# Column maxima of k on VectorE alone, the first k on two queues, and another order at the last output block

### What does this kernel compute?

```python
q_s = softmax(q, axis=channels);  k_s = softmax(k, axis=tokens)
kv  = einsum('bhsd,bhse->bhde', k_s, v)
x   = einsum('bhsd,bhde->bhse', q_s, kv)      # heads side by side: 2304 x 512
y   = softplus(x @ w_in)  @ w_out
out = elu(y @ w_in2)      @ w_out2
```

### What was edited?

It has three parts. First, for units 4 to 15 the two TensorE transposes go. VectorE turns the 96 x 128 partial maxima in blocks of 32 x 32, reduces each block along its rows, moves the parts of the three groups of 32 partitions beside each other with six reductions over one element, reduces over the three, and turns the result, broadcast along 32 columns, back into a row on 96 partitions. All this stands two steps after the unit's begin, where the second reduction stood one step after it. Second, the first unit's k and q are each loaded half by SyncE and half by ScalarE, k first; before, SyncE loaded k and ScalarE q. Third, in the last down-projection step the high products of the third block come after the low products of the first two; the last low part of g is made by VectorE and not GpSimd; ScalarE copies the first and the third block, VectorE the second; and the third block is stored in two halves by two queues.

```diff
+        k_part = k_max[:, 0:12].rearrange("p (a b) -> p a b", a=3)
+        k_top = k_max[:, 12:16]
...
-            load_k(0)
+            sp.dma_start(kb[0][:, :, 0, :], k[0, 0].rearrange("(p j) d -> p j d", j=J)).then_inc(k_in[0], 16)
+            sp.dma_start(qb[0][:, :, 0, :], q[0, 0, 0:MAIN].rearrange("(p j) d -> p j d", j=QJ)).then_inc(q_in[0], 16)
...
+            rows = [runs(LAST_TILE, m)[0][0] for m in range(3)]
+            sp.wait_ge(act_evac, 2 * LAST_TILE + 1)
+            sp.dma_start(rows[0], ostage[:, 0, :]).then_inc(out_done[0], 16)
+            sp.wait_ge(dve_evac, dve_before(LAST_TILE) + 1)
+            sp.dma_start(rows[1], ostage[:, 1, :]).then_inc(out_done[1], 16)
+            sp.wait_ge(act_evac, 2 * LAST_TILE + 2)
+            sp.dma_start(rows[2][:, C // 2:C], ostage[:, 2, C // 2:C]).then_inc(out_done[2], 16)
...
-                    g_low(g * FB + f, size(g))
+                    if g < LAST_TILE or f < FB - 1:
+                        g_low(g * FB + f, size(g))
...
-            for h in (0, 1):
-                src = q[0, h, 0:MAIN].rearrange("(p j) d -> p j d", j=QJ)
-                act.dma_start(qb[0][:, :, h, :], src).then_inc(q_in[0], 16)
+            act.dma_start(kb[0][:, :, 1, :], k[0, 1].rearrange("(p j) d -> p j d", j=J)).then_inc(k_in[0], 16)
+            act.dma_start(qb[0][:, :, 1, :], q[0, 1, 0:MAIN].rearrange("(p j) d -> p j d", j=QJ)).then_inc(q_in[0], 16)
...
-            out_copy(2 * TILES - 1)
-            act.wait_ge(act_evac, 4 * TILES)
-            for rows, c in runs(2 * TILES - 1, 1):
-                act.dma_start(rows, ostage[c:c + rows.shape[0], 1, :]).then_inc(out_done[1], 16)
+            act.wait_ge(out_done[0], stored(LAST_TILE, 0))
+            act.wait_ge(y_ready, y_before(LAST_TILE) + 1)
+            nc.scalar.copy(ostage[:, 0, :], y_bank[0]).then_inc(act_evac, 1)
+            act.wait_ge(out_done[2], stored(LAST_TILE, 2))
+            act.wait_ge(g_used, FB * (LAST_TILE + 1))
+            nc.scalar.copy(ostage[:, 2, :], y_bank[2]).then_inc(act_evac, 1)
+            act.wait_ge(act_evac, 2 * (LAST_TILE + 1))
+            act.dma_start(runs(LAST_TILE, 2)[0][0][:, 0:C // 2], ostage[:, 2, 0:C // 2]).then_inc(out_done[2], 16)
...
             def k_maximum_whole(u):
-                dve.wait_ge(kT_done, u + 1)
-                after_all(dve, bc_done, u)
-                nc.vector.reduce_max(k_stat[:, 0:1], u_bank[0][:, 0:SP], AX.X).then_inc(cmax_done, 1)
+                n = u - PAIRS
+                dve.wait_ge(kmax_done, n + 1)
+                if n:
+                    dve.wait_ge(xT_done, act_copied(u - 1))
+                else:
+                    dve.wait_ge(g_done, PAIRS)
+                nc.vector.transpose(max_row(u), k_max[:]).then_inc(kflip_done, 1)
+                dve.wait_ge(kflip_done, n + 1)
+                nc.vector.reduce_max(k_part[:, 0, :], max_row(u).rearrange("p (b i) -> p b i", b=4),
+                                     AX.X).then_inc(kpart_done, 1)
+                dve.wait_ge(kpart_done, n + 1)
+                for i in (1, 2):
+                    for a in range(3):
+                        other = (a + i) % 3
+                        nc.vector.reduce_max(k_part[32 * a:32 * (a + 1), i, :],
+                                             k_part[32 * other:32 * (other + 1), 0, :].rearrange("p (b o) -> p b o", o=1),
+                                             AX.X).then_inc(kmove_done, 1)
+                dve.wait_ge(kmove_done, 6 * (n + 1))
+                nc.vector.reduce_max(k_top, k_part.rearrange("p a b -> p b a"), AX.X).then_inc(cmax_done, 1)
+
+            def k_maximum_row(u):
+                dve.wait_ge(cmax_done, u + 1)
+                nc.vector.transpose(max_row(u).rearrange("p (b i) -> p b i", b=4),
+                                    k_top.rearrange("p (b o) -> p b o", o=1).to_broadcast([SP, 4, 32])).then_inc(bc_done, 1)
...
-                        if f == at + 1:
-                            k_maximum_whole(u)
                         if f == at + 2:
                             q_sums(u)
+                            k_maximum_whole(u)
                             q_factors(u)
+                            k_maximum_row(u)
                             k_subtract(u)
...
-            out_copy(2 * TILES - 1)
+            n, t = FB * (LAST_TILE + 1) - 1, size(LAST_TILE)
+            dve.wait_ge(g_done, n + 1)
+            dve.wait_ge(glo_done, n)
+            nc.vector.tensor_tensor(g_lo[:, n % 2, 0:t], fold[:, n % 2, 0:t], g_hi[:, n % 2, 0:t].bitcast(F32),
+                                    ALU.subtract).then_inc(glo_done, 1)
+            dve.wait_ge(out_done[1], stored(LAST_TILE, 1))
+            dve.wait_ge(y_ready, y_before(LAST_TILE) + 2)
+            nc.vector.tensor_copy(ostage[:, 1, :], y_bank[1]).then_inc(dve_evac, 1)
...
-            def k_max_transpose(u):
-                pe.wait_ge(kmax_done, u - PAIRS + 1)
-                if u > PAIRS:
-                    pe.wait_ge(xT_done, act_copied(u - 1))
-                else:
-                    pe.wait_ge(g_done, PAIRS)
-                nc.tensor.transpose(u_bank[0][:, 0:SP], k_max[:], ident[0:SP, 0:SP]).then_inc(kT_done, 1)
...
-                    high(m)
+                    if n < FB * (LAST_TILE + 1) - 1 or m < mb - 1:
+                        high(m)
                 pe.wait_ge(glo_done, n + 1)
                 for m in range(mb):
+                    if n == FB * (LAST_TILE + 1) - 1 and m == mb - 1:
+                        high(m)
                     last = low(m)
...
-                        if f == at + 2:
-                            k_max_broadcast(u)
...
-                        if f == at + 1:
-                            k_max_transpose(u)
```

More of the change, by code:

```diff
@@ L38, in build @@
     TILES = len(SIZES)
+    LAST_TILE = 2 * TILES - 1
+    assert SIZES[-1] == 3 * P
     STARTS = [sum(SIZES[:i]) for i in range(TILES)]
@@ L192, in build @@
         kmax_done, kT_done, cmax_done = sem("kmax_done"), sem("kT_done"), sem("cmax_done")
+        kflip_done, kpart_done, kmove_done = sem("kflip_done"), sem("kpart_done"), sem("kmove_done")
         bc_done, ksub_done, kexp_done = sem("bc_done"), sem("ksub_done"), sem("kexp_done")
@@ L365, in _ @@
                 load_piece(1, i)
-            for g in range(TILES, 2 * TILES):
+            for g in range(TILES, 2 * TILES - 1):
                 for m in range(blocks(g)):
-                    if g == 2 * TILES - 1 and m == 1:
-                        continue
                     if m < 2:
@@ L375, in _ @@
                         sp.dma_start(rows, ostage[c:c + rows.shape[0], m, :]).then_inc(out_done[m], 16)
+            rows = [runs(LAST_TILE, m)[0][0] for m in range(3)]
[5 more added lines that the diff above has]
+            sp.dma_start(rows[2][:, C // 2:C], ostage[:, 2, C // 2:C]).then_inc(out_done[2], 16)
             for m in range(4):
-                sp.wait_ge(out_done[m], stored(2 * TILES, m))
+                sp.wait_ge(out_done[m], stored(2 * TILES, m) + (16 if m == 2 else 0))
         @block.gpsimd
@@ L625, in k_maximum @@
                 dve.wait_ge(k_in[home(u)], 32 * nth(u))
-                after_all(dve, kT_done, u)
                 nc.vector.reduce_max(k_max[:].rearrange("p (h d) -> p h d", h=2),
```

### What does the profiler show before the change?

One profiled execution on the slowest core, in us unless ns is written; L12 is line 12 of the kernel. 1 busy time (PEld: TensorE's weight loads), 2 busy tenths in 40 slices (PEclk: granted clock), 3 DMA queues, 4 the chain that ended last, 5 costly groups with the idle time before them and its releaser, 6 DMA issues.

```text
span 855.3 us, 11348 instructions
## 1 busy us (share of the span) xinstructions
PE 846.4 (99%) x4470; PEld 723.6 (85%) x4470; DVE 331.9 (39%) x574; ACT 338.3 (40%) x610; POOL 308.0 (36%) x273
## 2 busy tenths in 40 slices
PE   8999999999999999999999999999999999999998
PEld 7787777877777779999998888888888888999996
DVE  5554575445644453233224222422242224223222
ACT  4856545344534444334666222322232223223221
POOL 4987633232223222222788322222222222222221
PEclk9999999999999999999999999999999999999999
DMA  9982101012111100001443000100010001001000
GB/s 193 268 223 56 41 1 40 17 29 52 27 41 41 41 1 1 1 1 50 123 125 97 0 1 1 50 0 1 1 49 1 1 1 50 0 1 38 1 1 37
DMA packets 68787, 36.37 MB, mean 43 GB/s; under 512 B 58240, under 2 KB 58240, under 8 KB 68736
## 3 DMA queue, kind: packets, MB, share of 16 engines
q1 hardware_dynamic: 67536, 35.14, 16.1%
q10 hardware_dynamic: 1200, 0.52, 0.2%
HBM read 30.93 MB, written 4.72 MB: 42 GB/s over the span
## 4 chain that ended last, share of the span: by engine, by line
PE 97%; ACT 1%; DMA 0%; DVE 0%; issue 0%; SPq 0%; DVEq 0%
PE h L915 30%; PE y L933 16%; PE y L950 15%; PE h L920 15%; PE y L954 8%; PE y L937 7%; PE u L856 1%; PE u L841 1%; PE h L900 1%; PE u L900 1%; DMA xy<-in_k_dram 0%; PE u L876 0%; PE y L866 0%; PE y L856 0%; PE h L801 0%; PE y L809 0%
## 5 line engine op out<-in xcount | busy, mean ns | idle before, releaser
L407 POOL TENSOR_TENSOR g_lo<-fold,g_hi 128x512 fp32r<-128x512 f32 (+1 forms) x160 | 188.9, 1181 | 468.1 <-DVE fold L731 286.1
L915 PE MATMUL h<-x_hi,w_hi 128*128 128x512 f32 (+1 forms) x464 | 171.8, 370 | 0.0
L915 PE MATMUL h<-x_hi,w_lo 128*128 128x512 f32 (+1 forms) x464 | 170.9, 368 | 0.0
L728 DVE SCALAR_TENSOR_TENSOR g_hi<-fold,h 128x512 fp32r<-128x512 f32 (+1 forms) x80 | 50.8, 634 | 267.7 <-PE y L954 233.7
L525 ACT ACTIVATE fold<-h 128x512 f32<-128x512 f32 (+1 forms) x80 | 44.4, 555 | 260.7 <-PE h L920 260.7
L920 PE MATMUL h<-x_lo,w_hi 128*128 128x512 f32 (+1 forms) x464 | 113.8, 367 | 0.0
L515 ACT ACTIVATE fold<-h 128x512 f32<-128x512 f32 (+1 forms) x78 | 43.2, 554 | 164.0 <-PE h L920 163.4
L718 DVE SCALAR_TENSOR_TENSOR g_hi<-h,fold 128x512 fp32r<-128x512 f32 (+1 forms) x78 | 49.5, 635 | 131.3 <-PE y L937 108.8
L915 PEld LDWEIGHTS h<-x_hi,w_hi 128*128 128x128 f32 x464 | 87.2, 188 | 11.6
L915 PEld LDWEIGHTS h<-x_hi,w_lo 128*128 128x128 f32 x464 | 87.3, 188 | 11.1
L920 PEld LDWEIGHTS h<-x_lo,w_hi 128*128 128x128 f32 x464 | 85.1, 188 | 10.7
(11 more groups left out here) (131 smaller groups left out, 1231.9 us busy)
## 6 DMA issues: line engine op xcount, KB each, us to landing
w_raw<-in_moe_w_in_dram SPq DMA_DIRECT2D x24, 256.0 KB, 4.1
w_raw<-in_moe_w_out_dram SPq DMA_DIRECT2D x24, 256.0 KB, 3.7
out_dram<-ubuf SPq DMA_DIRECT2D x15, 256.0 KB, 2.8
ubuf<-in_k_dram SPq DMA_DIRECT2D x20, 144.0 KB, 3.0
ubuf<-in_v_dram SPq DMA_DIRECT2D x20, 144.0 KB, 3.3
ubuf<-in_q_dram SPq DMA_DIRECT2D x20, 128.0 KB, 2.9
early<-in_moe_w_in_dram SPq DMA_DIRECT2D x8, 256.0 KB, 3.9
early<-in_moe_w_out_dram SPq DMA_DIRECT2D x8, 256.0 KB, 5.4
```

Source lines behind the costliest of these rows:

```text
L407: nc.gpsimd.tensor_tensor(g_lo[:, n % 2, 0:t], fold[:, n % 2, 0:t], g_hi[:, n % 2, 0:t].bitcast(F32), ALU.subtract).then_inc(glo_done, 1)
L728: nc.vector.scalar_tensor_tensor(out=g_hi[:, n % 2, 0:t], in0=a, scalar=-1.0, in1=h, op0=ALU.add, op1=ALU.max).then_inc(ghi_done, 1)
L915: nc.tensor.matmul(hidden_bank(n)[:, 0:t], w(f // 4, kk)[:, f_cols(f)], x_hi[:, kk, 0:t], start=(kk == 0 and w is w_in_hi), stop=False)
```

### How long did it take before?

| | |
|---|---|
| median of 3 runs (lowest, highest) | 858.22 us (858.03, 858.27) |
| the profiled execution, its span | 857.41 us, 855.3 us |
| granted TensorE clock, mean | 0.999 |
| TensorE busy (weight loads, which overlap) | 846.4 us, 99% (723.6 us) |
| VectorE, ScalarE, GpSimd busy | 331.9, 338.3, 308.0 us |
| the chain that ended last | PE 97%, ACT 1% |

### Faster or slower?

The kernel now needs 0.65% less time.

The kernel after takes 852.67 us (median of four runs, 852.57 to 853.78) against 858.16 us before (858.03 to 858.27): 5.5 us less, ratio 0.9935 with a 95% interval of 0.9919 to 0.9951. The prediction was 855.0 us with a range of 853.3 to 856.7.

What follows compares the result with a forecast made beforehand. The prediction took TensorE to bound the kernel where the change acts and summed 2.5 us (transposes), 0.2 (start) and 0.5 (end) to 3.2 us less: 855.0 us, range 853.3 to 856.7.

Steps and rivals of the forecast that it cites:

- The mechanism: Units of batches 1 to 3: TensorE, busy 99% of the span, bounds the kernel; what leaves its queue shortens the end.
- the price of the transposes on TensorE: Twelve units: transpose of the maxima about 0.12 us, broadcast about 0.09; 12 x 0.21 = 2.5 us saved.
- VectorE's longer chain: Twelve units: it delays the exponential of k and g, TensorE stalls 0.5 us each, 6 us, giving 861; slower: chance 0.05.
- The end: Last block's copy moves from VectorE (0.69) to ScalarE (0.53 each), other blocks leave earlier, less in flight: 0.5 us saved.
- The start: First k on two queues: most of TensorE's 0.36 us wait goes, later q loads keep the old order; 0.2 us saved.

### Why the prediction had the direction right and the size too small

**The main cause.** The 5.5 us come for the greater part from two small fp32 transposes per unit that left TensorE's full queue in each of twelve units, and from a wait that left with them: in the traces 3.4 and 0.9 us, less 0.3 of new stalls. Moved to VectorE alone, with the start and the end left as they were, the kernel took 854.09 us against 858.25, 4.2 us less. In the two traces the stretch of these units is 4.05 us shorter, and the lead of the kernel after does not change from there to the last matmul.

**The mechanism was right.** The forecast held that TensorE bounds this stretch and that what leaves its queue shortens the end. Two idle transposes per unit put back on TensorE, with nobody waiting for them, brought back 4.1 us (856.74 against 852.67; 4.4 when each is set against the kernel before of its own series). In the trace 3.4 us of this are the transposes and 0.5 us is one wait for VectorE behind a late load.

**The step that failed: the price of the transposes on TensorE.** The prediction took 0.21 us per unit, 2.5 us in all. Measured in the traces it is about 0.30 in ten units and less in two (0.14 and 0.22), 3.4 in all. The prediction had subtracted matmuls at 0.23 us each and had looked only as far as the second matmul behind a transpose. It had read the 0.23 from the seven matmuls just behind a transpose (1.61 us), and these stand further apart than others: twelve undisturbed matmuls take 2.71 us, 0.226 each. So a part of the transpose's delay falls on the matmuls further behind, and the prediction took it for their usual distance. Comparing each whole group of twelve with one that has no transpose in it would have priced it: in the kernel before 2.88 and 2.86 us against 2.73, which makes 0.28 per unit.

**A term that was left out: the wait that went with the transpose.** The forecast counted the instruction and not its semaphore. In the kernel before, the transpose of the maxima writes to a bank that ScalarE is still copying the preceding unit's x from. In two units, 5 and 6, TensorE stood in its queue for that copy: from one group of low products to the next 3.36 us before and 2.72 after in one of them, 0.64 us for a transpose worth 0.15. The two waits cost 0.9 us (0.48 and 0.42), which the prediction's sum put at nothing. With idle transposes and this wait put back, the same distance was 3.25 us, and 2.87 with the transposes alone; the medians were 857.56 and 856.74 us.

**What VectorE's longer chain cost.** The forecast named it as the way to a slower kernel, 0.5 us in each of twelve units. It takes 2.1 us per unit in place of 0.26, and in ten of the twelve units this cost TensorE nothing. In two units the exponential of k came later than the product with v wanted it. One of them, before (TensorE alone) and after (with ScalarE's exponential, which waited for VectorE):

```profile
237.65 1.07 PE L920 MATMUL h<-x_lo,w_hi 128*128 128x512 f32 x4
238.65 0.92 PE L856 MATMUL u<-ubuf 96*64 96x65 f32 x24
```

```profile
234.07 1.07 PE L962 MATMUL h<-x_lo,w_hi 128*128 128x512 f32 x4
234.35 0.84 ACT L475 ACTIVATE ubuf<-ubuf 96x768 f32<-96x768 f32 x1 [2.69 <-DVE ubuf L681]
235.25 0.92 PE L898 MATMUL u<-ubuf 96*64 96x65 f32 x24
```

After, the product starts 1.18 us behind the group of low products, right after the exponential's end at 235.19; before, it started 1.00 us behind it. From this group of low products to the next the two units lost 0.13 and 0.21 us. So 3.4 + 0.9 - 0.3 makes the 4.0 us of this stretch.

**The end**, the new order of the last step with its copies and stores, was put at 0.5 us and agrees with what could be measured: 0.2 us from the last matmul to the end of the span, and some 0.3 us of time behind the span (1.95 to 2.15 us in 59 executions with the old end, 1.75 to 1.87 in 46 with the new one). The end alone gave 0.8 us less, with an interval of 0.1 to 1.7. The reasons that the prediction gave, a shorter last copy and fewer stores in flight, were not tested one by one; the last copy takes 0.58 us on ScalarE, not 0.53.

**The start**, the first k and q on two queues, was put at 0.2 us. TensorE's wait for the first k goes (0.36 us in the first trace, 0.94 and 1.18 in two others with the old loads), but TensorE then waits 0.7 to 1.1 us for a v load in three traces with the new ones. The start alone took 857.65 us against 858.25, and its interval includes no difference. In the loop the five traces with the new loads stand at 43.23 to 44.25 us for the same matmul, the three with the old at 43.41 to 43.90. So no run shows the 0.2; whether the start gives anything is open.

**What is open.** 4.05 us in the units, 0.25 ahead of them and 0.5 at the end make 4.8 us, as the profiled executions differ (857.41 and 852.57). The medians differ by 5.5, with an interval of 4.2 to 7.0, from four runs each. The profiled execution before was 0.75 us faster than its kernel's median, and what made it faster was not found. A first k that came early (0.36 us of wait) does not explain it: another trace with the old loads waited 0.94 us for k and reached the loop no later (43.41 against 43.48 us). The medians of the three parts alone add up to about the whole, 4.2 + 0.6 + 0.8 = 5.6, but the 0.6 of the start is within the noise.

### What carries over to other kernels?

On an engine that is full, price an instruction that leaves by a stretch with it against the same stretch without it, and not by its record or by the distance of its nearest neighbours: many small ones multiply the error. Then look at the waits that leave with it: here the matmuls behind a waiting transpose came later by the whole wait (0.49 us in one place). Ten small instructions on an engine that is idle more than half of the time are free only as long as what follows them has slack, so look for the unit with the least.

### What did the runs show of the hardware?

An fp32 transpose of 96 x 128 or a broadcast of the same size on TensorE has a record of 0.25 to 0.28 us in the kernel before, but in a dense stream of matmuls 0.226 us apart it pushes what follows by only 0.14 to 0.16 us (and by less, 0.06 to 0.08, at three of 24 places). The Trainium skill gives about 275 ns for a bf16 transpose of 128 x 128 in the context of a kernel ("TensorE: Matmul & The Clock Gate", "Part 4: PE-mode transpose"); the records here, of fp32 and 96 x 128, lie near it, and the cost in the stream is about half of it.

VectorE's transpose of 96 x 128 fp32 in blocks took 0.28 to 0.31 us, from SBUF to PSUM both times. A reduction over one element on 32 partitions has a record of 0.15 us, and six of them in a row took 1.03 us, though each touches four numbers per partition.
